# Experts and gated product in one block, with the expert rows kept in compact order and the output rows scattered at the end

## The chip, the cores and the metric

One core of one Trainium2 chip runs one program. The metric is the device time of an execution in microseconds (us); lower is better. TensorE is the matrix engine, VectorE and ScalarE the vector and activation engines, GpSimd the fourth compute engine, and the sync engine only issues transfers. In rows of the profile they are PE (its weight loads PEld), DVE, ACT, POOL and SP; a name with q is the engine's queue.

## The reference

Three layers one after the other, all in float32:

```python
# attention: a gated recurrence over 768 steps, batch 4, 8 heads of 40; its output is x: 3072 tokens x 320
logits = x @ w_gate                      # 320 x 8
e_idx = np.argmax(logits, axis=1)        # one expert of 8 for each token
gate_w = softmax(logits)[token, e_idx]
eom = sigmoid(x @ w_output_gate)
for e in range(8):
    mask = e_idx == e
    h = np.maximum(x[mask] @ w1[e], 0.0) # 320 -> 1024
    out[mask] = gate_w[mask, None] * eom[mask, e, None] * (h @ w2[e])
# gated product, x is the experts' output
gate = sigmoid(x @ w_gate2)              # 320 -> 1536
y = (gate * (x @ w_val)) @ w_out         # 1536 -> 320
```

## The kernel before

The program has four blocks, in each of which every engine has its own list of instructions; a block ends when all engines have come to its end. The first makes tables for attention's gates, the second (`attention`) computes attention in chunks of 128 time steps by four batches, which are 24 tiles of 128 tokens. It also routes: each token gets a row in the region of its expert in a buffer in memory (`xs_sorted`, 8 regions, 384 wide), GpSimd scatters the tokens there, and VectorE at the end computes `tile_tables`: which expert each of MT = 31 tiles of 128 rows belongs to, where its rows start (`row_in`), and in which of three slots of SBUF its weights lie. 31 is the most tiles that 3072 tokens of 8 experts can fill (24 + 7); those not needed run on rows that nobody uses.

All large products use float32 split in two, a rounded high part and a low remainder, and leave out low times low.

`experts` goes over the 31 tiles. In step t TensorE does: 8 transposes of the hidden tile of t - 1 (`h_transposes`), layer 1 of tile t (16 matmuls of 512 columns), 3 transposes of the input of tile t + 1, and layer 2 of tile t - 1 (24 matmuls of 320 columns). ScalarE rounds the high parts, applies relu to half of the hidden tile and copies the result out (`result`), VectorE subtracts the low parts and does the other half. The sync queue loads the input of tile t + 3 and then stores the result of tile t, 128 rows, at row 128 t of `ys_sorted`. GpSimd brings the weights: `split` waits until a slot is free, loads raw weights, and subtracts the low parts (`low_part`, L130) for eight experts; at its end it issues six loads of the gated weights (L1024), which land long before they are used. After the last tile, VectorE's `scales` computes from the kept logits where each token's result lies (`keep.pos`) and the factor gate_w * eom (`keep.scales`).

`gated` is a block of its own. It goes over 6 tiles of 512 tokens (128 time steps by 4 batches). For each, GpSimd gathers the tokens' rows of `ys_sorted` with four indirect transfers (L1311), multiplies them by their factor (L1316), and TensorE transposes them (12 transposes). Then follow twelve groups f of 128 hidden columns: 8 matmuls for the gate (`hidden`, L1455), 8 for the value, and the 12 output matmuls of group f - 1 (L1467 to L1469) into four accumulators. Between them ScalarE computes the sigmoid, VectorE the product, ScalarE its high part, VectorE its low part. The next tile's transposes lie at f = 2, 5 and 8. The gated weights are split in pairs of groups (`high_parts` on ScalarE, `low_of_group` on VectorE), the first pair ahead of tile 0, the others inside it; ahead of tile 0 the block also waits for the gathers. The results are copied out (L1351, L1407) and stored by the sync queue in token order (L1325), four stores a tile.

Of the kernel before, what the change touches and what calls it, by code (L numbers as in the profile page):

```python
# [6 lines left out]
P = 128  # L7
B, H, S, DH = 4, 8, 768, 40
# [165 lines left out]
def gate_tables(nc, keep, ig_d, fg_d, o_d, wr_d, q_d, k_d, kv_d):  # L174

    with ExitStack() as stack:
# [51 lines left out]
        def _(pool):  # L228
# [31 lines left out]
            nc.gpsimd.memset(keep.fresh[:, :, 0:1], 0.0)  # L260
            nc.gpsimd.memset(keep.sgn[:, :, WS - 1:E - 1:WS], 1.0 - WS)
# [101 lines left out]
def attention(nc, keep, q_d, k_d, kv_d, xs_d, w1_d, w2_d):  # L363

    with ExitStack() as stack:
# [18 lines left out]
        num = m.sb("num", [P, E, 1])  # L384
# [8 lines left out]
        rowf = m.sb("rowf", [1, MT + 1, 1])  # L393
        old = m.sb("old", [SR, NG, SG * V1])
# [250 lines left out]
        def _(dve):  # L645
# [101 lines left out]
            def tile_tables():  # L747
# [25 lines left out]
                step(nc.vector.tensor_reduce(before[:], ctmp[:], AX.X, ALU.add))  # L773

# [13 lines left out]
                nc.vector.tensor_copy(keep.row_in[:], rowf[:].rearrange("p t o -> p (t o)"))  # L788

# [143 lines left out]
def experts(nc, keep, xs_d, ys_d, w1_d, w2_d, wgv_d, wo_d):  # L933

    FB = FE
    HW = F1 // 2
    with ExitStack() as stack:
# [5 lines left out]
        shift = m.sb("shift", [P, E - 1, 1])  # L943
        past = m.sb("past", [P, NU, E - 1])
        moved = m.sb("moved", [P, NU, 1])
        chosen_gate = m.sb("chosen_gate", [P, NU, 1])
        sum_exp = m.sb("sum_exp", [P, NU, 1])
        largest = m.sb("largest", [P, NU, 1])
        shifted = m.sb("shifted", [P, NU, E])
        one = m.sb("eone", [P, NU, E])  # L950
# [5 lines left out]
        p_h = [m.ps(f"ep_h{n}", [P, HW]) for n in range(2)]  # L956
        p_th = [m.ps(f"ep_th{n}", [P, FB // 2, P]) for n in range(2)]
        p_x = m.ps("ep_x", [P, KF + 1, P])
        p_y = m.ps("ep_y", [P, DM])
# [18 lines left out]
        y_kept = m.sem("y_kept")  # L978
        ticks = m.sem("eticks")

        def lone(eng):

            eng.sem_inc(ticks, 1)

# [3 lines left out]
        def _(pool):  # L988
# [20 lines left out]


# [8 lines left out]
            g0, g1, grem, o0, o1 = gated_raw(keep)  # L1019
            for n, (dst, src) in enumerate(((g0, wgv_d[0:P, :]), (g1, wgv_d[P:2 * P, :]), (grem[0:REM, :], wgv_d[KF * P:DM, :]),  # L1020
# [3 lines left out]
                pool.dma_start(dst, src).then_inc(keep.g_in[n // 4], 16)  # L1024

        @block.sync
        def _(sp):
# [8 lines left out]
            def store(t, j):  # L1036
# [4 lines left out]
                sp.dma_start(ys_d[bass.ds(t * P, P), :], y[j][:]).then_inc(y_out[j], 16)  # L1041


            for t in range(3):
                load(t, t % 2)
            with sp.Fori(0, (MT - 3) // 2) as i:
                for j in (1, 0):
                    t = i * 2 + (4 - j)
                    load(t, j)
                    store(t - 3, 1 - j)  # L1050
# [566 lines left out]
```

## Time and profile before

| | |
|---|---|
| runs, median (lowest to highest) | 931.6 us (931.3 to 936.99), 3 runs |
| the profiled execution | 935.96 us |
| its span, first to last instruction | 934.4 us |
| TensorE busy | 853.9 us, 91% of the span |
| VectorE, ScalarE, GpSimd busy | 404.7 (43%), 281.3 (30%), 280.1 us (30%) |
| mean granted TensorE clock | 0.963 of full |
| sigmoid of a group (ScalarE L1360), mean of one | 600 ns |
| product of gate and value (VectorE L1417), mean of one | 691 ns |
| store of an expert tile, issue to landing | 1.9 us |
| last VectorE instruction of attention ends | 223.04 us |

Times in the trace count from the first instruction of the span. The granted clock is the TensorE clock that the throttle allowed, in parts of 2.4 GHz. The ends of matmuls are modelled, so those of neighbours overlap; the distance of two starts tells their pace.

### The profile page before, as it was taken

The numbers are of one execution on the slowest core, as the hardware profiler recorded it, in microseconds if no ns is written. First come the engines' busy times: TensorE is split into PE (matmuls) and PEld (weight loads), VectorE is DVE, ScalarE is ACT, GpSimd is POOL, SyncE is SP. The second block draws the span as 40 slices with busy tenths as digits, with TensorE's granted clock in tenths as the row PEclk, the third lists the DMA queues.
The fourth block names the chain that finished last, engine by engine and source line by source line (L and its number), as shares of the span: only waits on it lengthen the run. The fifth ranks groups of instructions, "written<-read, shape, count | busy, mean of one in ns | idle before, by whom it ended". The sixth has DMA issues, their size and how long they took to land. (4 is left out here: it accounts for less than half of the span.)

```text
span 934.4 us, 16420 instructions
## 1 busy us (share of the span) xinstructions
PE 853.9 (91%) x4941; PEld 754.2 (81%) x4942; DVE 404.7 (43%) x770; ACT 281.3 (30%) x592; POOL 280.1 (30%) x279
## 2 busy tenths in 40 slices
PE   0999999981999999999899499999999999999997
PEld 0898888871888889899798388888888888888886
DVE  8588889873232222322224555333233323322222
ACT  3434444321232222332222343222222222222221
POOL 8234335654357666645000601103003003000000
PEclk9999999965999999999999699999999999999999
DMA  6445478504897789966410200101001001000000
GB/s 250 131 124 167 144 252 239 142 18 165 242 290 218 235 258 272 286 166 218 156 39 34 76 1 21 42 1 34 28 0 34 29 0 34 28 0 0 29 1 28
DMA packets 55170, 103.48 MB, mean 111 GB/s; under 512 B 5920, under 2 KB 41120, under 8 KB 54368
## 3 DMA queue, kind: packets, MB, share of 16 engines
q0 software_dynamic: 20080, 57.55, 21.3%
q1 hardware_dynamic: 30960, 38.01, 12.6%
q10 hardware_dynamic: 4096, 7.51, 2.6%
q8 instruction: 17, 0.28, 0.1%
q14 instruction: 17, 0.14, 0.1%
HBM read 86.53 MB, written 16.32 MB: 110 GB/s over the span
## 5 line engine op out<-in xcount | busy, mean ns | idle before, releaser
L1455 PE MATMUL p_g<-wt 128*128 (+1 forms) x576 | 145.7, 395 | 2.3 <-issue 2.3
L1455 PE MATMUL p_v<-wt 128*128 (+1 forms) x576 | 142.9, 390 | 0.0
L1417 DVE TENSOR_TENSOR gh<-p_v,sg 128x512 f32<-128x512 f32 x72 | 49.8, 691 | 207.9 <-PE p_v L1455 199.8
L1455 PEld LDWEIGHTS p_v<-wt 128*128 128x128 f32 x576 | 108.3, 188 | 22.7 <-DVE gh L1417 0.2
L1455 PEld LDWEIGHTS p_g<-wt 128*128 128x128 f32 x576 | 106.1, 190 | 21.6 <-issue 2.7
L130 POOL TENSOR_TENSOR wt<-raw,wt 128x2048 f32 (+5 forms) x26 | 101.4, 3908 | 63.4 <-DMA wt<-in_w 44.6
L1177 PE MATMUL ep_h<-wt,exh 128*128 x310 | 95.8, 407 | 6.4 <-POOL wt L130 5.0
L1311 POOL DMA_INDIRECT yg<-ys_sorted,keep_pos x24 | 23.9, 995 | 224.8 <-PE gp_x L1444 217.8
L1467 PE MATMUL p_o<-wt,ghh 128*128 128x320 f32 x288 | 90.4, 314 | 0.5 <-DVE ghl L1419 0.5
L1468 PE MATMUL p_o<-wt,ghh 128*128 128x320 f32 x288 | 89.0, 309 | 0.0
L1469 PE MATMUL p_o<-wt,ghl 128*128 128x320 f32 x288 | 88.8, 308 | 0.0
L1363 ACT CAST ghh<-gh 128x512 fp32r<-128x512 f32 x72 | 44.6, 620 | 146.1 <-DVE gh L1417 146.1
L1113 DVE TENSOR_TENSOR ehl<-ep_th,ehh 128x512 fp32r<-128x512 f32 x62 | 40.0, 686 | 112.3 <-ACT ehh L1089 112.3
L1360 ACT ACTIVATE sg<-p_g 128x512 f32<-128x512 f32 x72 | 43.2, 600 | 140.7 <-PE p_g L1455 140.7
L1194 PE MATMUL ep_y<-wt,ehh 128*128 x248 | 79.7, 322 | 1.8 <-DVE ehl L1113 1.8
L1195 PE MATMUL ep_y<-wt,ehh 128*128 x248 | 77.0, 311 | 0.0
L1196 PE MATMUL ep_y<-wt,ehl 128*128 x248 | 76.8, 310 | 0.0
L1419 DVE TENSOR_TENSOR ghl<-gh,ghh 128x512 fp32r<-128x512 f32 x72 | 55.1, 765 | 49.4 <-ACT ghh L1363 49.4
L1177 PEld LDWEIGHTS ep_h<-wt,exh 128*128 128x128 f32 x310 | 56.7, 191 | 18.9 <-issue 7.8
L849 PE MATMUL p_y<-v,prb 128*128 128x41 f32 x384 | 54.4, 282 | 5.8 <-DVE prb L654 5.6
L849 PEld LDWEIGHTS p_y<-v,prb 128*128 128x128 f32 x384 | 51.7, 202 | 7.7 <-DVE prb L654 7.5
L826 PE MATMUL p_s<-qd,ktk 120*128 120x384 f32 x144 | 56.9, 478 | 0.0
(225 smaller groups left out, 1440.4 us busy)
## 6 DMA issues: line engine op xcount, KB each, us to landing
wt<-in_w POOLq DMA_DIRECT2D x8, 1280.0 KB, 9.9
raw<-in_w POOLq DMA_DIRECT2D x7, 1280.0 KB, 15.3
wt<-in_w POOLq DMA_DIRECT2D x8, 1024.0 KB, 6.0
raw<-in_w POOLq DMA_DIRECT2D x7, 1024.0 KB, 12.4
kv<-in_kv ACTq DMA_DIRECT2D x20, 320.0 KB, 3.1
xin<-xs_sorted SPq DMA_DIRECT2D x32, 192.0 KB, 3.5
ys_sorted<-ey SPq DMA_DIRECT2D x31, 192.0 KB, 1.9
ktk<-in_k SPq DMA_DIRECT2D x24, 180.0 KB
```

Of the source, the lines that this page charges most:

```text
L130: ins = nc.gpsimd.tensor_tensor(dst, raw, high.bitcast(F32), ALU.subtract)
L826: nc.tensor.matmul(p_s[j][:, 0:w, :], ktk[b][0:w * DH, g, :], qd[b][0:w * DH, g * SG:g * SG + w, :], start=True, stop=True)\
L849: last = nc.tensor.matmul(intra[:, h, :], prb[j][:, hh, :], v1[b][:, h, :], start=True, stop=True)
L1177: nc.tensor.matmul(p_h[n][:], lhs, wt[:, bass.ds(at + (col + n * HW), HW)], start=(i == 0), stop=False)
L1194: nc.tensor.matmul(p_y[:], hh[:, f, :], wt[:, bass.ds(at + (L2HI + f * DM), DM)], start=(f == 0), stop=False)
L1195: nc.tensor.matmul(p_y[:], hh[:, f, :], wt[:, bass.ds(at + (L2LO + f * DM), DM)], start=False, stop=False)
L1196: last = nc.tensor.matmul(p_y[:], hl[:, f, :], wt[:, bass.ds(at + (L2HI + f * DM), DM)], start=False, stop=(f == FB - 1))
L1419: nc.vector.tensor_tensor(hl[f % 2][:], h[f % 2][:], hh[f % 2][:].bitcast(F32), ALU.subtract).then_inc(hl_done, 1)
L1455: last = nc.tensor.matmul(bank[:], w, x.rearrange("p u t -> p (u t)"), start=(i == 0), stop=(i == len(pairs) - 1))
L1467: nc.tensor.matmul(p_o[b][:], hh[f % 2][:, tok], oh[:, f, :], start=(f == 0), stop=False)
L1468: nc.tensor.matmul(p_o[b][:], hh[f % 2][:, tok], ol[:, f, :], start=False, stop=False)
L1469: last = nc.tensor.matmul(p_o[b][:], hl[f % 2][:, tok], oh[:, f, :], start=False, stop=(f == FB - 1))
```

## The change

`experts` and `gated` become one function, `feed_forward`, with one block.

- `ys_sorted` now has 3072 rows in expert order without gaps. `tile_tables` also computes `row_out`, the first row of each tile. A tile writes 128 rows; those past its expert's end are overwritten by the next tile, so each store waits until the one before it has landed. An empty expert still gets one tile (the first threshold is -1).
- A gated tile is 512 successive rows of that buffer, loaded by plain transfers of the sync queue (`tokens`). Positions, choice and scales are computed by VectorE in expert steps 0 to 2 (`places`, `chosen`, `scales`), ScalarE's two exponentials in step 2.
- A table in memory (`token_table`, 3072 entries of 8 bytes: token number and factor) is scattered by GpSimd with 24 indirect transfers after the last expert's weights, and loaded back in expert order (`sorted_tokens`).
- The last expert step has the 12 transposes of gated tile 0 in place of the 3 of a tile 31, which no longer is loaded. The gated tiles follow on each engine without an end of block. ScalarE's first casts lie ahead of the last expert result, and it waits for the last stores before tile 0, as the output tiles now use the experts' result and input buffers.
- The output rows are written by GpSimd with indirect transfers to their token's row, four for each tile.
- PSUM is laid out as eight banks that both parts use; the hidden tiles of the gated part use the experts' tiles; the low parts of the gated weights lie in six pieces in parts of the weight slots that are free.

```diff
@@ tile_tables
+                step(nc.vector.tensor_tensor(ctmp[:], cmp_[:], num[0:1, 0:E - 1].rearrange("p e o -> p o e").to_broadcast([1, T, E - 1]), ALU.mult))
+                step(nc.vector.tensor_reduce(startf[:], ctmp[:], AX.X, ALU.add))
...
+                step(nc.vector.tensor_tensor(startf[:], startf[:], before[:], ALU.add))
+                step(nc.vector.tensor_scalar(startf[:], startf[:], -float(NT), None, ALU.add))
+                step(nc.vector.tensor_tensor(startf[:], startf[:], real[:], ALU.mult))
+                step(nc.vector.tensor_scalar(startf[:], startf[:], float(NT), None, ALU.add))
+                nc.vector.tensor_copy(keep.row_out[:], startf[:].rearrange("p t o -> p (t o)"))
@@ GpSimd
+            def sorted_tokens():
+
+                nc.gpsimd.iota(pay[:].bitcast(I32)[:, :, 0].rearrange("p (c b) -> p c b", b=B), [[P, NC], [S, B]],
+                               base=0, channel_multiplier=1).then_inc(pay_ready, 1)
+                pool.wait_ge(pay_ready, 2)
+                for u in range(NU):
+                    pool.indirect_dma_start(out=tab_d, out_offset=bass.IndirectOffsetOnAxis(ap=keep.pos[:, u:u + 1], axis=0),
+                                            in_=pay[:, u, :], in_offset=None).then_inc(tab_out, 16)
+                pool.wait_ge(tab_out, 16 * NU)
+                pool.dma_start(order[:], tab_d.rearrange("(u p) w -> p u w", p=P)).then_inc(tab_in, 16)
+
+            def scaled_rows(T):
+                for b in range(B):
+                    pool.wait_ge(yg_in[b], T * 16 + 16)
+                    nc.gpsimd.tensor_tensor(yg[b][:], yg[b][:], order[:, T * B + b, 1:2].to_broadcast([P, DX]), ALU.mult).then_inc(yg_scaled, 1)
+
+            def scattered_rows(T):
+                for b in range(B):
+                    pool.wait_ge(o_copied[b // 2], T * 2 + (b % 2 + 3))
+                    lone(pool)
+                    pool.indirect_dma_start(out=out_d, out_offset=bass.IndirectOffsetOnAxis(ap=order[:].bitcast(I32)[:, T * B + b, 0:1], axis=0),
+                                            in_=ob[b], in_offset=None).then_inc(stored[b], 16)
...
+            sorted_tokens()
+            pool.wait_ge(tab_in, 16)
+            for T in range(3):
+                scaled_rows(T)
+            for T in range(NTILE):
+                scattered_rows(T)
+                if T + 3 < NTILE:
+                    scaled_rows(T + 3)
@@ sync queue
+            def store(t, j, before):
+                row = sp.value_load(keep.row_out[0:1, bass.ds(t, 1)], min_val=0, max_val=NT)
...
+                sp.wait_ge(y_out[1 - j], before * 16 + 16)
+                lone(sp)
+                sp.dma_start(ys_d[bass.ds(row, P), :], y[j][:]).then_inc(y_out[j], 16)
+
+            def tokens(T):
+                for b in range(B):
+                    u = T * B + b
+                    sp.dma_start(yg[b][:], ys_d[u * P:(u + 1) * P, :]).then_inc(yg_in[b], 16)
...
+            kept = (MT - 3) // 2
+            for j in range(2):
+                sp.wait_ge(y_out[j], 16 * kept + 16)
+            tokens(0)
             for t in range(MT - 3, MT):
+                store(t, t % 2, (t + 1) // 2)
             sp.wait_ge(y_out[0], 16 * ((MT + 1) // 2) + 16)
             sp.wait_ge(y_out[1], 16 * (MT // 2) + 16)
+            for T in range(1, NTILE):
+                sp.wait_ge(gxt_done, KB * T)
+                tokens(T)
@@ ScalarE
+            step(LAST - 1, 1, (LAST - 1) // 2)
+            step(LAST, 0, (LAST - 1) // 2)
+            act.wait_ge(keep.g_in[0], 64)
+            act.wait_ge(keep.g_in[1], 32)
+            high_parts(0)
+            result(LAST, LAST % 2, LAST // 2)
+            out_high(0)
+            act.wait_ge(y_out[0], 16 * ((MT + 1) // 2) + 16)
+            act.wait_ge(y_out[1], 16 * (MT // 2) + 16)
+            tile(0)
@@ VectorE
+                if isinstance(t, int) and t < 3:
+                    (places, chosen, scales)[t]()
@@ TensorE
                 layer1(t, at)
-                x_transposes(t + 1, 1 - j, i + 1)
+                if isinstance(t, int) and t == LAST:
+                    for k in range(KB):
+                        gx_transposes(0, k)
+                else:
+                    x_transposes(t + 1, 1 - j, i + 1)
                 layer2(t - 1, at_before)
...
+            h_transposes(LAST)
+            layer2(LAST, final)
+            pe.wait_ge(y_done, LAST + 2)
             tile(0)
```

## Rows read from the trace of the kernel before

**Rows 1.** The page: TensorE's busy share in 40 slices, in tenths.

```profile
PE   0999999981999999999899499999999999999997
```

**Rows 2.** Stretches: busy us (instructions) of PE, PEld, DVE, ACT, POOL; clock, DMA.

```profile
510.00:514.20 4.20, 4.19 (x19) 3.93 (x17) 2.91 (x10) 0.00 (x0) 0.00 (x0) 0.60 0.02 4
514.20:529.90 15.70, 3.15 (x12) 2.02 (x13) 6.47 (x15) 5.27 (x13) 9.75 (x12) 0.58 0.23 68
...
541.00:603.00 62.00, 62.00 (x326) 54.49 (x325) 31.97 (x48) 21.87 (x39) 7.46 (x8) 1.00 0.05 13
```

**Rows 3.** Timeline, 508 to 543 us: start, duration, engine, line, operation [idle before].

```profile
508.88 0.41 PE L1194 MATMUL ep_y<-wt,ehh 128*128 x1 [1.83 <-DVE ehl L1113]
...
513.88 0.31 PE L1196 MATMUL ep_y<-wt,ehl 128*128 x1
...
514.66 0.22 ACT L1079 COPY ey<-ep_y 128x64 f32<-128x64 f32 x1
...
517.56 1.14 ACT L1338 CAST wt<-raw 128x512 fp32r<-128x512 f32 x2 [2.31 <-PEq L937]
...
523.48 3.18 POOL L1316 TENSOR_TENSOR yg<-yg,scales 128x384 f32<-128x384 f32 x4
...
529.91 3.75 PE L1455 MATMUL p_g<-wt 128*128 128x512 f32 x8 [2.30 <-issue]
...
530.54 1.28 ACT L1360 ACT_TABLE_LOAD   x1
...
540.92 2.00 PE L1455 MATMUL p_g<-wt 128*128 128x512 f32 x8
...
542.75 1.98 PE L1455 MATMUL p_v<-wt 128*128 128x512 f32 x8
```

**Rows 4.** Timeline of TensorE, last expert step: its spare and its hidden transposes.

```profile
502.16 0.49 PE L1166 MATMUL ep_x<-identf,xin 128*128 128x128 f32 x3
506.01 1.03 PE L1186 MATMUL ep_th<-identf,eh 128*128 128x128 f32 x8
```

**Rows 5.** Timeline of GpSimd: its first instruction after the gated weights' loads.

```profile
517.27 0.20 POOL L1301 MEMSET gidentf<- 128x128 f32 x1 [83.89 <-POOLq L937]
```

**Rows 6.** Timeline of attention: a GpSimd subtraction and a VectorE product beside it.

```profile
187.26 2.90 POOL L130 TENSOR_TENSOR wt<-raw,wt 128x1280 fp32r<-128x1280 f32 x1
187.31 3.20 DVE L685 TENSOR_TENSOR xo<-ysum,x_all 128x320 f32<-128x320 f32 x1
```

**Rows 7.** Timeline of the sync queue: the store of expert tile 27.

```profile
490.06 0.36 SPq L1041 DMA_DIRECT2D ys_sorted<-ey  x1
```

**Rows 8.** Queues (packets, MB, share of 16 engines) and issues (count, size, us to landing).

```profile
q0 software_dynamic: 20080, 57.55, 21.3%
q1 hardware_dynamic: 30960, 38.01, 12.6%
...
xin<-xs_sorted SPq DMA_DIRECT2D x32, 192.0 KB, 3.5
...
raw<-in_wo POOLq DMA_DIRECT2D x1, 640.0 KB, 22.0
yg<-ys_sorted,keep_pos POOLq DMA_INDIRECT x24, 3.0
...
xs_sorted<-stage_last,pos_last POOLq DMA_INDIRECT x2, 4.1
```

**Rows 9.** Timeline of GpSimd: attention's last scatter, and the experts' first instruction.

```profile
221.28 0.96 POOL L540 DMA_INDIRECT xs_sorted<-stage_last,pos_last  x1 [0.30 <-issue]
...
228.30 0.20 POOL L989 MEMSET identf<- 128x128 f32 x1 [6.05 <-POOLq L365]
```

**Rows 10.** Timeline of GpSimd in expert step 2.

```profile
257.61 5.73 POOL L130 TENSOR_TENSOR wt<-raw,wt 128x2560 f32 x1
```

**Rows 11.** Timeline, the end: the copies of the last results and their stores.

```profile
929.83 0.75 ACT L1351 COPY ob<-p_o 128x320 f32<-128x320 f32 x2 [2.91 <-PE p_o L1469]
...
930.43 1.97 SPq L1325 DMA_DIRECT2D out<-ob  x4
```

More of the change, by code:

```diff
@@ new lines, in _ @@
+            x_high(0)
+            for t in range(3):
+                step(t, t % 2, (t - 1) // 2)
+            with act.Fori(1, (MT - 1) // 2 - 1) as i:
+                step(i * 2 + 1, 1, i)
+                step(i * 2 + 2, 0, i)
+            step(LAST - 1, 1, (LAST - 1) // 2)
[5 more added lines that the diff above has]
+            out_high(0)
@@ new lines, in _ @@
+            x_low(0)
+            for t in range(3):
+                step(t)
+            with dve.Fori(1, (MT - 1) // 2 - 1) as i:
+                step(i * 2 + 1)
+                step(i * 2 + 2)
+            step(LAST - 1)
+            step(LAST)
+            dve.wait_ge(keep.g_in[0], 64)
+            low_of_group(0)
+            dve.wait_ge(keep.g_in[1], 32)
+            out_low_of(0)
+            tile(0)
+            tile(1)
+            with dve.Fori(2, NTILE - 1) as T:
+                tile(T)
@@ new lines, in outputs @@
+            def outputs(T, f):
+                n = T * GB + f
+                if isinstance(T, int) and T == 0 and f % GW == 0:
+                    pe.wait_ge(out_low, f // GW + 1)
+                pe.wait_ge(ghh_done, n + 3)
+                pe.wait_ge(ghl_done, n + 1)
+                if f == 0:
+                    pe.wait_ge(o_copied[0], T * 2 + 2)
+                    pe.wait_ge(o_copied[1], T * 2 + 2)
+                for b in range(B):
+                    tok = slice(b * P, (b + 1) * P)
+                    nc.tensor.matmul(p_o[b], ghh[f % 2][:, tok], oh[:, f, :], start=(f == 0), stop=False)
+                    nc.tensor.matmul(p_o[b], ghh[f % 2][:, tok], ol[:, f, :], start=False, stop=False)
+                    last = nc.tensor.matmul(p_o[b], ghl[f % 2][:, tok], oh[:, f, :], start=False, stop=(f == GB - 1))
+                last.then_inc(o_done, 1)
@@ new lines, in tile @@
+            def tile(T, last=False):
+                par = T & 1
+                pe.wait_ge(gxh_done, T * KB + KB)
+                pe.wait_ge(gxl_done, T * KB + KB)
+                for f in range(GB):
+                    n = T * GB + f
+                    if isinstance(T, int) and T == 0 and f % GW == 0:
+                        pe.wait_ge(low_done, (KF + 1) * (f // GW + 1))
+                    pe.wait_ge(sig_done, n + 1)
+                    hidden(p_g[f % 2], T, par, f, 0).then_inc(gate_done, 1)
+                    pe.wait_ge(gt_done, n + 2)
+                    hidden(p_v, T, par, f, 1).then_inc(val_done, 1)
+                    if not last and f in X_AT:
+                        gx_transposes(T + 1, X_AT.index(f))
+                    if f:
+                        outputs(T, f - 1)
+                    elif not (isinstance(T, int) and T == 0):
+                        outputs(T - 1, GB - 1)
```

583 lines of the change are left out of this document (253 added, 330 removed).

## Prediction

> **What bounds the kernel now.** I read the page first: the share of busy time by engine (TensorE 91%, the others at most 43%, in the table above) and the span in 40 slices [rows 1]. TensorE's digits are 9 nearly everywhere, with three holes: the start, the hand-over from attention to the experts (slice 10) and the one from the experts to the gated product (slice 23). The last two are where one block of the program ends and the next begins; the change deletes the second. The table of stretches [rows 2] then says what each stretch is worth. From 541 to 603 us TensorE is busy in every microsecond at full granted clock, and so it stays nearly to the end: there no work on VectorE, ScalarE, GpSimd or a queue is worth anything unless it makes TensorE wait. Between 514.2 and 529.9 TensorE works 3.15 of 15.70 us, at a granted clock of 0.58. That is what can be won, and the timeline there [rows 3] shows why it is lost. The last layer-2 matmul of the experts ends at 514.19. ScalarE copies it out until 514.88, the row goes to memory, and only when it has landed does the block end (ScalarE's first cast of the next block, 517.56). GpSimd issues four gathers, scales four tiles from 523.48 to 526.66, TensorE transposes them, ScalarE and VectorE split the result, and the first gated matmul starts at 529.91. It takes 3.75 us for 8 matmuls, against 1.83 at full clock (540.92 to 542.75). That is the third of the tile's twelve column groups (8 matmuls of the gate, 8 of the value, and the 12 output matmuls of the group before), from which on TensorE never stops; it starts at 540.92. So 26.7 us lie between the last expert matmul and that steady state.
>
> **What the change puts there.** I follow TensorE from the same 514.19.
> 1. In the last expert step the 3 transposes of an unused 32nd tile become the 12 transposes of gated tile 0: 9 more. Eight such transposes take 1.03 us [rows 4], 0.13 or less each: 1.1 us. Their copies on ScalarE (3 for 1) and VectorE (3 for 1) lie beside layer 2 of the tile before, some 3.6 us (502.4 to 506.0 [rows 4]): nothing. If that cover were gone they would cost about 1.2 us.
> 2. TensorE then waits only for ScalarE's copy of the last result, 514.19 to 514.88, with the signal 0.8 us. The casts of the first weights (two by ScalarE, 1.14 us for both [rows 3]; four instructions of VectorE, about 2.4) now lie ahead of it, beside the last layer 2, which takes 5.3 us (508.88 to 514.19): nothing. The weights themselves had long been loaded, as GpSimd issued them by 433.4 [rows 5].
> 3. Three sets of 8 matmuls follow (gate and value of group 0, gate of group 1), 1.83 each: 5.5 us. The fourth needs the first product, which needs the first sigmoid, and ScalarE now waits ahead of it for the last store of the experts to land, since the output tiles reuse those buffers. Queued behind that wait are the second group's casts (1.14 + 0.72), the table load (1.28) and the sigmoid (0.60); VectorE's product (0.69) waits for them (means of the table above; table load and casts in rows 3, the 0.72 of the output rows' cast from the same timeline). The store lands some 2.0 us after the copy (514.88 to about 516.9, where the block ended; ScalarE starts at 517.56 after it). So from the end of the copy: 2.0 + 0.1 + 1.14 + 0.72 + 1.28 + 0.6 + 0.7 = 6.6 us, against 5.5 of matmuls: TensorE waits 1.1 us.
> 4. The fourth set, 1.8, and the first 12 output matmuls, 1.8 (12 at a pitch of 0.147).
> Sum: 1.1 + 0.8 + 5.5 + 1.1 + 1.8 + 1.8 = 12.1 us, for 26.7: a gain of 14.6 us.
> 5. One thing is taken back. The scaling of tile 1's rows on GpSimd (4 x 0.8 us) now falls from about 521.3 to 524.5, over VectorE's subtraction behind the first product. Two tiles in SBUF as inputs stop VectorE while GpSimd works: the product of x and its gate in attention took 3.20 us beside a GpSimd subtraction of 2.90 us [rows 6], and 0.49 without one. I take 0.7 us (bounds 0 and 3). The Trainium skill, SBUF - State Buffer, section Who interferes with whom, says that an operation of VectorE with two SBUF inputs and a GpSimd one that reads SBUF exclude each other for a whole instruction, and that a reduction never meets this; rows 6 agree with the first, none here shows the second.
>
> **What hides the preparation.** Tile 0's rows are loaded by the sync queue after the store of tile 27 has landed: issued at 490.06 [rows 7], landed about 492; the load takes 3.5 (the loads of xin [rows 8]), to 495.6, and the four scalings 3.2 us, to about 499. TensorE wants them at the end of the last layer 1, where the transposes of the spare tile stand, 502.16 [rows 4]: 3 us of cover. If it is gone, each us costs one. The sync queue's next store comes 8.5 us after that one, so no store is held up. The new table needs 24 scatters of 8-byte entries from GpSimd, one each 1.26 us by the last scatters of attention (the fourth starts at 221.28 [rows 9], the third 1.26 ahead of it), 30 us from 433.4: to 465, then one load. GpSimd was idle for 83.89 us there [rows 5]; nothing else is queued behind it. The landing of neither is in this trace. Lower bound: as an attention scatter, 4.1 us [rows 8]. Upper bound: the loads of weights ahead in the same queue land after 22.0 us [rows 8], 454, and the 6144 small packets (scatter and load) cost what a packet of the sync queue costs on average: 12.6% of 16 x 934.4 us over 30960 packets, 61 ns; 384 an engine, 23 us [rows 8]. Both together end before about 490, ahead of the rows themselves. So I take nothing.
>
> **The smaller edits.** The routing tables get 7 more VectorE instructions ahead of the experts: two on 224 elements (0.40 each with their wait), four on 32 (0.21), one cast: 1.8 us. VectorE ended there at 223.04 (table above) and GpSimd, whose last scatter had still to land, began the next block at 228.30 [rows 9]: 5 us of cover, nothing; without it 1.8. Positions, choice and scales, 4.9 us of VectorE after the last tile before (508.6 to 513.2 and 515.3 to 516.6 in the timeline), go to steps 0 to 2, where VectorE idles 3.7 us before its subtractions. The third piece waits for ScalarE's exponentials and could run into GpSimd's subtractions from 257.61 to 263.34 [rows 10]; VectorE's subtraction of 258.83 would then start 4.5 us late and TensorE, which needs it some 2.8 us after its end, would lose 1.8. It has from 255.2 to 257.6 for 1.4 us of work, so I take 0, with bounds 0 and 3.6. Each store waits for the one before: stores are 8 to 9 us apart and land in 1.9 (table above): nothing. The number of expert tiles (31) stays, compact rows or not. In tiles 0 to 4 the scatters of GpSimd, four per tile, are waited for only by the copies of the next tile's result, some 65 us later: nothing.
>
> **The end.** Here the scatter is bare. The last matmul ends at 929.80, the copies by 930.72; the sync queue issued four stores from 930.43, and the span ended at 934.40 [rows 11]. Now GpSimd issues from about 930.6, with 1.26 us between [rows 9], so that the fourth starts at 934.4, and one lands 3.0 to 4.1 us after its start (gathers 3.0, attention's last scatters 4.1 [rows 8]). With 3.2 and 0.2 after it the end is 937.8: +3.3 us (bounds 2.6 and 4.3). The Trainium skill, DMA: Bandwidth & Descriptors, section Anatomy of one DMA, puts the fixed cost at about 2.0 us for a DMA of GpSimd whatever its size; that would give an end near 936.9, +2.5, and for the table's scatters as little trouble as I assume.
>
> **The sum.** -14.6 + 0.7 + 3.3 = -10.6 us. The profiled execution took 935.96 us (span 934.4 and 1.6 around it), 4.4 above the median of the runs, 931.6; the terms are waits and do not scale with that. Forecast: 925.4 for a run like the profiled one, 921.0 for the median.
>
> **Rivals.**
> First, the clock. Before the last layer 2 TensorE had waited 1.83 us; the granted clock in 510 to 514.2 is 0.60 [rows 2, 3]. The new order starts tile 0 right behind that, with two waits of about 1 us. If the chip grants only 1.2 GHz (the lower of its two levels) up to group 2, each set of 8 takes up to 3.75 instead of 1.83: four sets and the outputs 9.5 us more, of which 1.1 swallow the wait, and half of that if the clock returns in between, as it did at 513.3 in the old run after some 3.3 us. Price 2 to 8 us: 923 to 929. For it: the waits remain. Against: before the old drop the wait was longer and stood behind transposes.
> Second, the small costs add up: the port in steps 0 to 2 (1.8 to 3.6), a scatter's landing of 4.3, a port wait of 3 in tile 0, less cover in front. Together 5 to 10 us: 926 to 931, no measurable change.
> Third, slower: the table is late. TensorE stands at the 12 transposes until the scaling is done. The gain is used up when that is 10.6 us late, at 502.2 + 10.6 = 512.8. The table must then land by 509.6, for scaling takes 3.2; from the weights' landing at 454 these are 56 us, so the point is 145 ns for each of the 384 packets an engine has. The GpSimd queue's own packets cost 159 ns on average (21.3% of 16 x 934.4 over 20080), but carry 2.9 KB each, against 1.2 KB at 61 ns on the other; 8 bytes should be below the smaller. At 200 ns the table lands at 531, 32 us too late: 953. For this rival speaks that no row shows 8-byte packets. [...]
> Fourth, more is gained: the last layer 2 no longer at the lower clock, no port wait: 3 us more, 917.
>
> **Chances.** Forecast as worked out (918.5 to 923.5) 0.54; clock 0.17; small costs 0.15; late table 0.06; more gained 0.08. A measurement of this kernel can tell about 1%, 9.3 us, from no change, and the forecast lies just beyond it. Faster by over 1% (below 922.3): most of the first, the fourth and a little of the clock, 0.58; within 1%: 0.35; slower: 0.07. The range reaches from the fourth rival, 916, into the second, 929.5.
>
> **What the new profile would show.** No hole at the hand-over: from the last expert layer 2 to group 2 of gated tile 0 about 12 us instead of 26.7, with ScalarE waiting for the store ahead of its second group of casts, and one TensorE wait of about 1 us ahead of the second value block. The 12 transposes without a wait ahead of them; if there is one, the table or the rows were late. The attention hand-over still 16 us long. The gated tiles at the same pace; four scatters at the end 1.3 us apart and a span that ends some 8 us after the last matmul instead of 4.6. What would prove me wrong: a clock below 1 across the first gated groups, VectorE instructions of 3 to 6 us in expert steps 0 to 2, or new waits inside the gated tiles.

## Result and profile after

The changed kernel took 926.88 us (median of 20 runs, 923.72 to 934.54), the kernel before 933.92 us (20 runs beside them, 929.28 to 938.09). The ratio is 0.994, interval 0.9921 to 0.9958: 5.6 us less (3.9 to 7.4), where 10.6 were forecast; the two medians by themselves lie 7.0 us apart. That is faster, but by less than the 1% that counts as a difference here. Repeated on another chip the changed kernel had 0.997 (0.994 to 1.0001).

The two profiled executions took 935.96 and 932.65 us, with spans of 934.4 and 931.0. Their difference, 3.4 us, isn't the effect of the change: attention alone, which the change doesn't touch before its last tables, ended 4.5 us apart. So stages are compared here, each from one named instruction to another, and several profiles of each order stand side by side. The first row of the page that answers to [rows 1]:

```profile
PE   0999999971999999999999899999999999999993
PEclk9999999985999999999899999999999999999997
```

The hole at slice 23 is gone (8 where it was 4), and the last digit is 3 where it was 7. The table measures it (us; the last expert result is the start of ScalarE's copy of it, the hand-over ends at group 2 of gated tile 0, the tail lies between the last matmul and the end of the span):

| profile | experts start | to last expert result | last layer-2 matmul ends to group 2 | group 2 to last matmul | tail |
|---|---|---|---|---|---|
| before | 228.30 | 286.0 | 26.7 | 388.9 | 4.6 |
| after | 223.80 | 295.1 | 11.3 | 387.5 | 13.5 |
| changed again (first experiment) | 227.69 | 286.1 | 11.3 | 387.5 | 13.5 |
| before without drains (ninth experiment) | 221.14 | 285.3 | 26.8 | 388.9 | 4.6 |

**The hand-over.** The timeline of the changed kernel there, which answers to [rows 3, 4] (start, duration, engine, line, operation, idle before and what ended it):

```profile
505.69 1.47 PE L1471 MATMUL bank<-identf,yg 128*128 128x128 f32 x12
...
510.52 1.03 PE L1435 MATMUL bank<-identf,eh 128*128 128x128 f32 x8
...
518.41 0.31 PE L1445 MATMUL bank<-wt,ehl 128*128 x1
518.86 0.42 ACT L1197 COPY ey<-bank 128x320 f32<-128x320 f32 x1 [5.48 <-PE bank L1445]
519.18 0.22 ACT L1198 COPY ey<-bank 128x64 f32<-128x64 f32 x1
...
519.45 5.73 PE L1484 MATMUL bank<-wt 128*128 128x512 f32 x24 [0.73 <-ACT ey L1198]
519.69 0.33 SPq L1158 DMA_DIRECT2D ys_sorted<-ey  x1
...
521.59 1.14 ACT L1220 CAST wt<-raw 128x512 fp32r<-128x512 f32 x2 [1.57 <-DMA ys_sorted<-ey]
...
523.38 1.28 ACT L1246 ACT_TABLE_LOAD   x1
...
524.09 4.25 POOL L1105 TENSOR_TENSOR yg<-yg,order 128x384 f32<-128x384 f32 x4 [22.20 <-DMA yg<-ys_sorted]
524.29 1.34 DVE L1355 TENSOR_TENSOR wt<-raw,wt 128x640 fp32r<-128x640 f32 x1
524.68 0.60 ACT L1246 ACTIVATE sg<-bank 128x512 f32<-128x512 f32 x1
525.55 0.68 DVE L1379 TENSOR_TENSOR eh<-bank,sg 128x512 f32<-128x512 f32 x1
...
526.28 2.13 PE L1484 MATMUL bank<-wt 128*128 128x512 f32 x8 [1.10 <-DVE eh L1379]
```

The 12 transposes of gated tile 0 have no wait ahead of them. After the last expert matmul TensorE waits 0.73 us for ScalarE's copy, runs three sets of 8, waits 1.10 us for the first product, and reaches group 2 at 530.01. ScalarE's 1.57 us of idle time ahead of its casts, ended by the store of the last expert result, is the added wait. Group 2 (the third of the tile's twelve groups) is where TensorE's steady run begins. The table of stretches, which answers to [rows 2] (busy us and instructions of PE, PEld, DVE, ACT, POOL; granted clock, DMA share, GB/s), says at what clock:

```profile
510.00:518.70 8.70, 6.87 (x37) 6.38 (x35) 3.51 (x6) 2.55 (x6) 0.00 (x0) 0.80 0.06 23
518.72:530.01 11.29, 9.46 (x44) 7.79 (x45) 6.63 (x10) 6.71 (x12) 4.25 (x4) 1.00 0.27 87
541.00:603.00 62.00, 62.00 (x328) 54.60 (x328) 27.67 (x43) 20.77 (x37) 7.65 (x8) 1.00 0.07 24
```

**The preparation.** GpSimd's timeline after its loads of the gated weights ([rows 5] show it idle there before): 24 scatters of the table at a pitch of 1.27 us, the first at 431.67 and the last at 461.06, and then

```profile
466.76 1.48 POOL L1100 DMA_DIRECT2D order<-token_table  x1 [4.73 <-DMA token_table<-pay,keep_pos]
498.62 3.27 POOL L1105 TENSOR_TENSOR yg<-yg,order 128x384 f32<-128x384 f32 x4 [30.37 <-DMA yg<-ys_sorted]
```

The last scatter had landed by 466.7, 5.7 us after its start, and the load of the table took 4.8 us from issue to landing. GpSimd then waited until 498.62 for the expert rows, not for the table. The scaling ended at 501.9, 3.8 us ahead of the transposes.

**The end.** Timeline, and two stretches of 1 us; it answers to [rows 11]:

```profile
917.22 0.31 PE L1500 MATMUL bank<-wt,ehl 128*128 128x320 f32 x1
917.57 0.75 ACT L1236 COPY ey<-bank 128x320 f32<-128x320 f32 x2 [2.90 <-PE bank L1500]
...
918.81 0.95 POOL L1111 DMA_INDIRECT out<-ey,order  x1 [57.21 <-ACT ey L1236]
...
922.60 0.96 POOL L1111 DMA_INDIRECT out<-xin,order  x1 [0.30 <-issue]
```

```profile
924.00:925.00 1.00, 0.00 (x0) 0.00 (x0) 0.00 (x0) 0.00 (x0) 0.00 (x0) 0.50 0.45 164
925.00:926.00 1.00, 0.00 (x0) 0.00 (x0) 0.00 (x0) 0.00 (x0) 0.00 (x0) 0.50 0.00 0
```

The four scatters are 1.26 us apart, as forecast. By 925.0 the last byte has moved. The span ends at 931.0: for 6 us no engine works and no queue moves anything. GpSimd's own sequencer does, though. Of the instructions at the end of the block (line L955) the trace has this one (engine, operation, count, shortest, median and longest in ns, start in us):

```profile
L955 POOLq DRAIN  x1: 5453/5453/5453, 925.4 to 925.4; - x1
```

A drain of GpSimd's transfer queue fills the stretch from 925.4 to 930.8. It is in no term of my sum, and the first experiments are about it.

**Expert step 2.** The other surprise, in the timelines of GpSimd, VectorE and TensorE, where [rows 10] stood (step 2 is VectorE's step; the wait it causes in TensorE is ahead of layer 2 of tile 2):

```profile
251.36 2.18 POOL L93 DMA_DIRECT2D raw<-in_w  x3
...
252.21 7.10 DVE L1321 TENSOR_TENSOR pay<-sum_exp,chosen_gate 128x24 f32<-128x24 f32 x1
...
253.55 5.71 POOL L130 TENSOR_TENSOR wt<-raw,wt 128x2560 f32 x1
...
260.71 0.41 PE L1443 MATMUL bank<-wt,ehh 128*128 x1 [2.12 <-issue]
```

```profile
260.80:266.00 5.20, 5.20 (x26) 5.19 (x27) 0.77 (x2) 0.00 (x0) 2.81 (x4) 0.67 0.30 84
```

The last of the small instructions that make the scales, a product of 24 columns, stood on VectorE for 7.10 us: through GpSimd's issues of transfers and then its whole subtraction. TensorE waited 2.12 us for what was queued behind it and went on at a granted clock of 0.67. From TensorE's first layer-1 matmul of tile 3 to that of tile 4 it took 12.3 us; where nothing is held this takes 8.4 to 8.6. Below, that is the length of the step.

### The profile page after: what moved, and what is told of

Same layout as the page of the kernel before. It is cut to its first block, busy times and chain, and to the rows that moved or that the text cites. A ratio compares the mean times of both kernels' runs of the same rounds, so it can differ in the third digit from the quotient of the medians.

```text
span 931.0 us, 16459 instructions
## 1 busy us (share of the span) xinstructions
PE 848.0 (91%) x4938; PEld 750.9 (81%) x4939; DVE 400.7 (43%) x776; ACT 280.9 (30%) x591; POOL 306.3 (33%) x304
## 4 chain that ended last, share of the span: by engine, by line
PE 54%; DMA 9%; POOL 6%; issue 4%; POOLq 1%; DVE 1%; ACT 0%; SPq 0%; ACTq 0%; DVEq 0%
PE bank L1484 28%; DMA wt<-in_w 6%; POOL wt L130 5%; PE bank L1498 4%; PE bank L1499 4%; PE bank L1500 4%; PE bank L1426 4%; DMA xin<-xs_sorted 3%; PE bank L1443 2%; PE bank L1444 2%; PE bank L1445 2%; PE bank L1435 1%; PE bank L1471 1%; PE bank L1427 1%; PE bank L1415 1%
## 5 line engine op out<-in xcount | busy, mean ns | idle before, releaser
L1484 PE MATMUL bank<-wt 128*128 (+1 forms) x1152 | 274.6, 390 | 1.8 <-DVE eh L1379 1.1
L1484 PEld LDWEIGHTS bank<-wt 128*128 128x128 f32 x1152 | 213.0, 188 | 43.3 <-DVE eh L1379 1.5
L1426 PE MATMUL bank<-wt,exh 128*128 x310 | 96.9, 411 | 4.6 <-POOL wt L130 2.7
L1498 PE MATMUL bank<-wt,ehh 128*128 128x320 f32 x288 | 89.9, 312 | 0.6 <-DVE ehl L1381 0.6
L1499 PE MATMUL bank<-wt,ehh 128*128 128x320 f32 x288 | 88.6, 307 | 0.0
L1500 PE MATMUL bank<-wt,ehl 128*128 128x320 f32 x288 | 88.4, 307 | 0.0
L1443 PE MATMUL bank<-wt,ehh 128*128 x248 | 81.4, 328 | 3.9 <-issue 2.1
L1444 PE MATMUL bank<-wt,ehh 128*128 x248 | 78.6, 317 | 0.0
L1445 PE MATMUL bank<-wt,ehl 128*128 x248 | 78.5, 316 | 0.0
L1381 DVE TENSOR_TENSOR ehl<-eh,ehh 128x512 fp32r<-128x512 f32 x72 | 49.9, 693 | 49.7 <-ACT ehh L1249 49.7
L1426 PEld LDWEIGHTS bank<-wt,exh 128*128 128x128 f32 x310 | 57.9, 195 | 16.6 <-issue 5.6
L1498 PEld LDWEIGHTS bank<-wt,ehh 128*128 128x128 f32 x288 | 54.0, 188 | 3.0 <-ACT ehh L1249 0.8
```

Source lines behind the costliest of these rows:

```text
L1381: nc.vector.tensor_tensor(ghl[f % 2], gt[f % 2], ghh[f % 2].bitcast(F32), ALU.subtract).then_inc(ghl_done, 1)
L1426: nc.tensor.matmul(p_h[n][:], lhs, wt[:, bass.ds(at + (col + n * HW), HW)], start=(i == 0), stop=False)
L1443: nc.tensor.matmul(p_y, hh[:, f, :], wt[:, bass.ds(at + (L2HI + f * DM), DM)], start=(f == 0), stop=False)
L1444: nc.tensor.matmul(p_y, hh[:, f, :], wt[:, bass.ds(at + (L2LO + f * DM), DM)], start=False, stop=False)
L1445: last = nc.tensor.matmul(p_y, hl[:, f, :], wt[:, bass.ds(at + (L2HI + f * DM), DM)], start=False, stop=(f == FB - 1))
L1484: last = nc.tensor.matmul(to[:], w, x, start=(i == 0), stop=(i == len(pairs) - 1))
```

## Experiments

Two main theories of the missing 5 us. The drain: at the end of its last block GpSimd drains its queue; with scatters directly ahead of it this is bare, and it was hidden before (3.14 us, from 784.9 on). And step 2: the product held on VectorE. Beside them smaller ones: ScalarE's wait, the table's place in the queue, chance. The first four kernels ran beside each other on one chip (before: 932.28 us, 23 runs), the next four on another (931.28, 23), the last two on a third (934.77, 17). Line numbers shift a little where code was added.

**1. The changed kernel again.**

> The changed kernel as it is, as the yardstick for the other three. Both theories expect the ratio to the kernel before that the first timing gave, 0.994 (0.992 to 0.996), and the same picture: 13.5 us from the last matmul to the end of the span, and a wait of TensorE of about 2 us in expert step 2. If the second is chance (the place of GpSimd's work against VectorE's), it is not there each time.

Measured: 929.9 us, ratio 0.997 (0.994 to 1.0001). Tail 13.47 us, hand-over 11.3, both as in the first profile, and the product in step 2 is held again (the step took 12.5 us). But from the experts' start to the last expert result it took 286.1 us, like the kernel before, not 295.1. What the first profile lost there varies between executions. Its largest single wait was this one, for rows of x behind the burst of gated weight loads (timeline of the changed kernel, first profile):

```profile
444.29 0.90 PE L1415 MATMUL bank<-identf,xin 128*128 128x128 f32 x3 [4.15 <-DMA xin<-xs_sorted]
```

**2. No drain at the end of the last block.** The scatters' own completion is still waited for.

```diff
-        block = stack.enter_context(nc.Block())
+        block = stack.enter_context(nc.Block(no_gpsimd_drain=True))
```

> The last block ends without GpSimd's drain of its transfer queue; all transfers are still waited for. Theory A (the drain at the end of the block, hidden in the kernel before as GpSimd had long finished there, costs 5.9 us behind the landing of the last scatter): from the last matmul to the end 13.5 becomes about 8 us, the time falls by 5 to 6 us. Theory B (the scatters themselves are slow to land or to be signalled): 13.5 stays, no change.

Measured: 922.06 us, ratio 0.9884 (0.9849 to 0.9918), apart from experiment 1 beside it. The timeline at its end:

```profile
core 0 of [0], span 924.1 us
...
915.76 0.31 PE L1500 MATMUL bank<-wt,ehl 128*128 128x320 f32 x1
...
921.13 0.96 POOL L1111 DMA_INDIRECT out<-xin,order  x1 [0.30 <-issue]
```

The last matmul ends at 916.07 and the fourth scatter starts 5.06 us later, as in the changed kernel (917.53 to 922.60). From its start to the end of the span are 3.0 us instead of 8.4. The tail is 8.0 us: the drain cost 5.5 (13.5 - 8.0, and 5.45 as an instruction), and what is left is as long as the tail of my forecast.

**3. The last tile's rows stored by the sync queue, drain kept.** The 512 output rows of the last gated tile go out plainly, in compact order, so to the wrong place.

```diff
-            for T in range(NTILE):
+            for T in range(NTILE - 1):
                 scattered_rows(T)
...
+            T = NTILE - 1
...
+                sp.dma_start(out_d[u * P:(u + 1) * P, :], ob[b]).then_inc(last_out, 16)
```

> The rows of the last gated tile are stored by the sync queue at successive rows, so 512 rows of the output stand in the wrong place; GpSimd issues nothing for that tile and ends some 60 us earlier. The drain stays. Theory A: the drain is hidden again, so last matmul to end 4.6 us as before the change, 8.9 us less in all. Theory B: the same 4.6, but then e2 shows no gain. If the drain's price did not depend on GpSimd's place in the order, but were paid by the block in any case, the end would stay 5 to 6 us longer: about 10.

Measured: 919.1 us, ratio 0.9861 (0.9824 to 0.9898). Timeline at its end:

```profile
core 0 of [0], span 914.3 us
...
909.68 0.30 PE L1510 MATMUL bank<-wt,ehl 128*128 128x320 f32 x1
...
911.56 0.88 SPq L1191 DMA_DIRECT2D out<-xin  x2
```

The tail is 4.3 us with the drain still in the program. GpSimd's last scatter had been issued some 60 us earlier, and its drain stands there:

```profile
L955 POOLq DRAIN  x1: 5127/5127/5127, 855.9 to 855.9; - x1
```

It is nearly as long as before, but it lies beside matmuls, as in the kernel before the change. So the drain doesn't get short; it costs nothing when GpSimd is done early. And scatters alone, without the drain, cost 8.0 - 4.3 = 3.7 us against plain stores.

**4. The product of the scales on GpSimd**, just ahead of the table's scatters.

```diff
-                nc.vector.tensor_tensor(pay[:, :, 1:2], sum_exp[:], chosen_gate[:], ALU.mult).then_inc(pay_ready, 1)
...
+                nc.gpsimd.tensor_tensor(pay[:, :, 1:2], sum_exp[:], chosen_gate[:], ALU.mult).then_inc(pay_ready, 1)
```

> The last step of the scales, a product with two inputs in SBUF, moves from VectorE in expert step 2 to GpSimd, just ahead of the table's scatters. In the changed kernel it stood 7.10 us on VectorE, from the start of GpSimd's transfer issues and through its subtraction, TensorE waited 2.12 us for what was queued behind and ran 3.3 us at the lower clock. Theory A (the product held VectorE's queue): no wait of TensorE in step 2, step 2 takes 8.6 instead of 12.6 us; in the total 2 to 4 us less, or less than that if TensorE then waits for weights instead. Theory B (the chain of weights from GpSimd sets the pace of steps 2 to 15, as waits for it stand in both kernels): step 2 gets shorter but the total doesn't change by over 1 us.

Measured: 926.52 us, ratio 0.9936 (0.991 to 0.9963). There the product took 0.23 us, and step 2 8.4 us instead of 12.3. But the time comes back as waits for GpSimd's weights in later steps. TensorE's timeline:

```profile
293.71 1.20 PE L1427 MATMUL bank<-wt,exh 128*128 x4 [0.77 <-POOL wt L130]
...
348.83 1.19 PE L1427 MATMUL bank<-wt,exh 128*128 x4 [1.85 <-POOL wt L130]
```

With two more (1.54 at 320.99, 0.84 at 375.37) these are 5.0 us in four places. The kernel before has the same four (1.03, 1.60, 1.25 and 1.08). In the first profile of the changed kernel two are left, 2.7 us together, since TensorE is already late. From the experts' start to the last expert result: 285.9 us here, 286.1 in experiment 1 with the product held, 286.0 before. So between these profiles the loss in step 2 is absorbed by the chain of weights (transfer, then subtraction). It is no rule, as the list of all profiles further down shows. The two times, 926.52 and 929.90 us side by side, leave room for anything from nothing to some 6 us, as the intervals overlap.

**5. ScalarE's wait one tile of casts later.**

```diff
+            tile(0)
             act.wait_ge(y_out[0], 16 * ((MT + 1) // 2) + 16)
             act.wait_ge(y_out[1], 16 * (MT // 2) + 16)
-            tile(0)
             tile(1)
```

> ScalarE waits for the experts' last stores only ahead of gated tile 1, where it first writes into their buffers, not ahead of tile 0. In the changed kernel TensorE waited 1.1 us ahead of the second value set, behind this wait. Theory A (the store's landing was the last to come, as the prediction's item 3 has it): the wait of 1.1 us is gone and group 2 starts 1.1 us sooner after the last expert matmul (10.2 for 11.3). Theory B (the casts, the table load and the sigmoid on ScalarE fill the time anyway): the wait stays at 0.5 us or more. Total: within the uncertainty of 1 us.

Measured: 927.87 us, ratio 0.9946 (0.9917 to 0.9974). TensorE's timeline at the hand-over:

```profile
519.83 7.59 PE L1484 MATMUL bank<-wt 128*128 128x512 f32 x32 [0.73 <-ACT ey L1198]
...
529.01 1.32 PE L1484 MATMUL bank<-wt 128*128 128x512 f32 x5
```

Four sets run without a break and group 2 starts 9.9 us after the last expert matmul instead of 11.3. So the wait for the store was the last to come, as item 3 has it. It is worth 1.4 us, which the runs can't tell from nothing.

**6. The table's scatters between the weight loads**, four behind each of the six loads, so that the loads come in a thinner stream.

```diff
+                table_part(range(4 * n, 4 * n + 4))
```

> GpSimd issues the six loads of the gated weights 5 us apart, with four of the table's scatters behind each, in place of all six at once and the 24 scatters behind them. Theory A (the burst of 6.7 MB starves the load of an expert tile's input; TensorE waited 2.3 to 4.2 us there in every profile, expert step 22 or 23 took 11 to 15 us): that wait is gone, steps 22 to 24 take 26 us in place of 29 to 32, the total falls by 3 to 4 us against the changed kernel. Theory B (the table's small packets are what slows the queues): the wait stays or spreads over several steps; in the kernel before, without a table, it was 2.5 us, which speaks against it.

Measured: 929.85 us, ratio 0.9959 (0.9927 to 0.9992): nothing that the runs can tell from the changed kernel. One of its twelve runs took 1725.92 us, which nothing here explains; the ratio is without it. The wait for x's rows shrank to 1.94 us and a second of 0.45 came two steps later. Steps 22 to 24 took 29.7 us (29.0 in experiment 1), not 26, and the stage to the last expert result 289.6 us, in the middle of what the changed order takes.

**7. Experiments 2, 4 and 5 together.**

> Three edits together: no drain of GpSimd's queue in the last block, the factor's product on GpSimd, ScalarE's wait later. With the drain 5.4 us, the product 0 to 1 and the wait 1 us: 6.5 to 7.5 us below the changed kernel, ratio to the kernel before near 0.987. If the product's delay in step 2 was paid in full, 10 us and 0.983.

Measured: 920.4 us, ratio 0.9855 (0.9812 to 0.9899), near the 0.987 expected. Tail 8.1 us, hand-over 9.9.

**8. Experiments 2, 4, 5 and 6 together, and no drain at the end of attention's block either.**

> As e7, with the weight loads apart (e6) and without the drain at the end of attention's block. Another 3 to 4 us for the loads. For the drain of attention there are two readings of its 6 us between GpSimd's last issue and the next block: if the transfers land about 3 us after it, the drain is the other 3 us and goes; if they land late, as my prediction read it, nothing is gained. Ratio to the kernel before 0.978 to 0.983.

Measured: 917.45 us, ratio 0.9834 (0.9793 to 0.9875), the fastest version: 15.5 us less than the kernel before. GpSimd's timeline at the end of attention, first of the changed kernel, then of this one:

```profile
216.93 0.96 POOL L542 DMA_INDIRECT xs_sorted<-stage_last,pos_last  x1 [0.30 <-issue]
223.80 0.20 POOL L1070 MEMSET identf<- 128x128 f32 x1 [5.92 <-POOLq L366]
```

```profile
216.39 0.96 POOL L542 DMA_INDIRECT xs_sorted<-stage_last,pos_last  x1 [0.30 <-issue]
221.43 0.20 POOL L1070 MEMSET identf<- 128x128 f32 x1 [4.08 <-POOLq L366]
```

GpSimd's idle time there is 1.8 us shorter (5.92 against 4.08; 5.92 against 4.37 in the tenth experiment, 6.05 [rows 9] against 3.61 in the ninth). TensorE's own gap between the two blocks is 14.0 us instead of 15.9. The trace of the kernel before has the drain in that idle time, too (line L365, the end of attention's block):

```profile
L365 POOLq DRAIN  x1: 2359/2359/2359, 225.7 to 225.7; - x1
```

The rest of the idle time is the landing of the scatters and the signals.

The held instruction is there in this kernel, too, though the product is not on VectorE. This time it is another one (VectorE's and GpSimd's timeline):

```profile
248.75 2.19 POOL L93 DMA_DIRECT2D raw<-in_w  x3
249.39 7.31 DVE L1325 TENSOR_SCALAR chosen_gate<-chosen_gate 128x24 f32<-128x24 f32 x1
250.95 5.71 POOL L130 TENSOR_TENSOR wt<-raw,wt 128x2560 f32 x1
```

Step 2 took 12.3 us again, and the kernel is the fastest all the same. Of the ten profiles of the changed order eight have such an instruction, of 6.8 to 7.6 us, and it ends with GpSimd's subtraction each time: the product in the first one and in experiments 1, 2 and 6, this `TENSOR_SCALAR` in experiments 3, 5, 8 and 10. The step then took 10.7 to 15.5 us. In experiments 4 and 7 nothing was held. The start times sort them: the `TENSOR_SCALAR` was held where it started 0.3 to 1.1 us behind the start of GpSimd's issues, and not where it started earlier (0.06 us behind it at the latest). In the latter case the product, if it was VectorE's, came 0.7 to 0.85 us behind that start and was held. So to move the product away doesn't remove the hold.

**9. The kernel before without drains** in attention, experts and gated product (the edit of experiment 2, three times).

> The kernel before the change, without GpSimd's drain at the end of attention, experts and gated product. Theory A (a drain costs only where GpSimd is the last to arrive): the end stays at 4.6 us from the last matmul and the hand-over to the gated product at its length, as GpSimd had been idle for 60 us or more at both; at attention's end the 6.05 us between its last scatter and the next block become 4.1, as in e8. In all 2 us less, ratio 0.998. Theory B (the drain costs every block about 5 us): 10 us or more less, ratio 0.99 or below, and the change would have gained nothing by merging that this edit does not.

Measured: 932.25 us, ratio 0.9983 (0.9958 to 1.0009). Tail 4.6 us and hand-over 26.8, both as with drains. What it can have gained is 2.4 us at attention's end (6.05 [rows 9] to 3.61), and the runs agree with that as well as with nothing.

**10. Experiment 8 with the table's scatters in their old place.**

> As e8, with the six loads of the gated weights in one burst again, and the table's scatters behind them. If the spreading was worth nothing, as e6 had it (ratio 0.996 where the changed kernel has 0.994 to 0.997), this one comes to the same 0.983 as e8; if it was worth 3 us, to 0.986. Two us below e7 for attention's drain.

Measured: 919.45 us, ratio 0.9839 (0.9803 to 0.9875), the same as 0.9834. The place of the table's scatters is worth nothing that the runs can tell. What counts is the drain: with it off (alone in the first, with other edits in the rest) the ratios are 0.9884, 0.9855, 0.9834 and 0.9839, with it on and scatters at the end 0.994, 0.997, 0.9936, 0.9946 and 0.9959.

## Why the prediction was wrong

The direction was right and the size was not: 5.6 us less instead of 10.6.

**The step that failed is "The end".** I put the fourth scatter 4.6 us behind the last matmul and the end of the span 3.4 us behind that: a tail of 8.0 us, +3.3. The tail was 13.5, +8.9. The term left out, taken at nothing, was GpSimd's drain at the end of the block, 5.5 us. Without it the tail is the forecast 8.0 us (experiment 2), but by some luck: the pitch of 1.26 us was right, the fourth scatter started 5.1 us behind the last matmul where I had 4.6, and the span ended 3.0 us behind that where I had 3.4. My upper bound of 4.3 didn't hold either, since it varied only the landing. The evidence lay in [rows 9]: 6.05 us between attention's last scatter and the next block. I read all of it as the landing (4.1 us from start to landing [rows 8] minus 0.96 of issue leaves 3.1) and didn't ask what the other 3 us were; 2.36 of them are the drain, which the same trace has as an instruction. In the last block of the kernel before it also stands, 3.14 us at 784.9, where it cost nothing because GpSimd had long been done. Neither gives the size: why the drain takes 5.45 us at the new end and 2.36 behind attention's scatters isn't shown.

**The hand-over** came out as worked out. The 9 more transposes cost 1.0 us (12 in 1.47, 3 in 0.49 [rows 4]; 1.1 forecast). From the last expert matmul to group 2 it took 11.3 us, where items 2 to 4 gave 11.0 and item 5 another 0.7. The two waits are 0.73 and 1.10 us (0.8 and 1.1). With the transposes that is 26.7 - 12.3 = 14.4 us gained (14.6 - 0.7 = 13.9 forecast).

**Item 5, the port,** fell elsewhere. GpSimd's scaling began 5.4 us behind the last expert matmul (524.09 after 518.72), where I had 7.1 (521.3 after 514.19): 1.7 us sooner. So it met not the subtraction behind the first product but the one ahead of it, VectorE's L1355 (1.34 us against 0.83 without it, at 520.13) and took 4.25 us itself against 3.27. The first product may have started some 0.2 us late by it, which is within the 1.10; the subtraction behind it took 0.73 us against 0.69.

**The clock**, my first rival, did not come about: a granted clock of 1.00 over the hand-over, although in 510 to 518.7 it had been 0.80. Nor did what the fourth rival had hoped for: the last expert layer 2 ran in part at the lower clock, as before.

**The table** was far in time, and the third rival had nothing to stand on: the scatters landed at their own pace, and the load took 4.8 us. I had bounded it from 4.1 to 23. The rows came at 498.6, where I had 495.6, but the transposes came later too (505.69 against 502.16 [rows 4]), so the cover was 3.8 us for 3.

**Positions, choice and scales** were taken at 0 with bounds 0 and 3.6. I asked when the third piece would start, and found that it ended ahead of the subtraction. It did start ahead of it, at 252.21, and was held all the same, from the transfer issues on. What failed here is the condition: I took the hold to begin with the subtraction, and it began with the issues. The step lost some 3.8 us, and in eight of ten profiles 2 to 7, mostly above the bound. What of that reaches the end isn't shown. (The stretches that I named for the old 4.9 us add up to 5.9.)

**The forecast of attention's hand-over** held: TensorE's gap there is 15.9 us, and was 16.0.

**The gated tiles** did not keep quite the same pace. Two transposes of the same place in successive tiles are 66.16 us apart in the changed kernel (550.32 and 616.48) and 66.38 before (544.57 and 610.95). From group 2 to the last matmul it is 387.5 us in all ten profiles of the changed order instead of 388.9 in both of the old one: 1.4 us gained that no step of mine had. Why a tile is 0.2 us shorter was not tried.

**The sum as measured.** -14.4 (hand-over), +8.9 (end) and -1.4 (tiles) are -6.9 us. The runs gave -5.6 (3.9 to 7.4 less) and, repeated, -2.8 (5.6 less to none). So there may be 1 to 4 us of loss more. The profiles show a place for it that no step of mine had. From the experts' start to the last expert result the changed order took 295.1 us in its first profile, then 286.1, 289.6, 287.3, 285.9, 291.5, 289.6, 290.0, 288.6 and 290.2 in experiments 1 to 8 and 10, a mean of 289.4; the old order took 286.0 and 285.3. That is 3.7 us more, of which the 9 transposes are 1.0. With the other 2.7 us the sum is -4.2, between the two measured values. Two profiles of the old order are few, so this is likely rather than shown.

Why the stage is longer stays open. The held instruction isn't all of it, as experiment 7 had none and took 290.0, and experiment 1 had one and took 286.1. GpSimd's last subtraction of weights ended 201.2 to 206.1 us after the experts' start (203.2 in the mean), and 200.6 and 201.8 in the old order, so the chain of weights itself came later. The sync queue's transfers changed as well: stores of expert rows took 3.1 to 4.6 us to land instead of 1.9. None of this was separated by an experiment.

## What to carry to other kernels

When a queue gets new work at the end of a block, look for what the end of the block itself does on that queue, and ask whether it was hidden so far; an unexplained remainder in one idle time, as in [rows 9], is the place to see it, and the drain stands in the trace as an instruction of its own, at the line of the block's end. Plain stores of the last tile by another queue, or a block without the drain when the transfers' completion is waited for anyway, give it back. And a stage with waits on several queues varies by itself, here by up to 9 us between profiles of one kernel: compare it from end to end, in several profiles of each order, before a term is charged to the sum.

## What the runs showed of the hardware

**GpSimd's drain.** With four scatters directly ahead of it, the drain at the end of the program took 5.45 us after the data had landed (tails of 13.5 and 8.0 us with and without it). In experiment 3 it took 5.13 us, but ended some 50 us before the program did and added nothing (4.3 us). At the end of attention it took 2.36 us, and in the kernel before 23.8 us behind the six loads of the gated weights (from 431.8) and 3.14 us at the end of the gated block, both hidden: experiment 9, without them, has the same hand-over (26.8 us) and tail (4.6 us).

**A small VectorE instruction held by GpSimd's transfer issue.** The product of two tiles in SBUF stood 7.10 us: 1.3 us of it beside GpSimd's issues, before the subtraction had begun. Three more profiles have it, with 7.24 to 7.25 us, 1.5 of it beside the issues. A TENSOR_SCALAR of 24 columns with one input stood 6.84 to 7.61 us in four others, the longest from 0.3 us after the start of the issues on. In the changed kernel four others with one input, two of them reciprocals, started within 0.6 us of the issues' start and ran in 0.17 to 0.30 us. The Trainium skill, SBUF — State Buffer, section Who interferes with whom, has a VectorE instruction with two SBUF inputs exclude a GpSimd one that reads SBUF, and a `tensor_scalar` only where it enters a 2-port mode; it infers that a `tensor_tensor` doesn't meet the making of descriptors. The trace agrees on the subtraction; in which mode the TENSOR_SCALAR ran the rows don't say. For the 1.3 to 1.5 us ahead of it the rows of four profiles speak against that inference, unless something else held the product there; no run separates the two.

**Short scattered entries are cheap.** 24 scatters of 8-byte entries cost 1.27 us each of GpSimd's time; the last landed within 5.7 us of its start, and the load of the table in 4.8 us. The last scatter of rows at the end had landed 2.4 us after its start (922.60 to 925.0). The Trainium skill, DMA: Bandwidth & Descriptors, section Anatomy of one DMA, gives about 2.0 us of fixed cost for a DMA of GpSimd; the trace agrees, with 0.96 us of issue in the 2.4.

**Stores of the expert rows land later in the changed order.** The page has them at a median of 1.9 us from issue to landing in the kernel before and 4.2 in the changed one (3.1 to 4.6 in its variants, 1.9 again in experiment 9). Among the changed order's profiles the length of the expert stage doesn't follow it (295.1 us at 4.2, 289.6 at 3.1 and at 4.6, 286.1 at 3.4), and the cause was not looked for.
